# The order in which SyncE sends weights, the token order and its index loads in a routed mixture

### Which function is being tuned?

```python
x = attention(q, k, v)                    # 1536 rows of 512
expert_idx = np.argmax(logits, axis=1)    # first mixture: 8 experts
for e in range(8):
    mask = expert_idx == e
    h = np.maximum(x[mask] @ w1[e], 0.0)
    out[mask] = gate_w[mask, None] * (h @ w2[e])
x = out
for e in range(4):                        # second mixture
    h = np.maximum(x @ moe2_w1[e], 0.0)
    out2 += p[:, e:e + 1] * (h @ moe2_w2[e])
```

### What does the change do?

SyncE runs the weight loads of the two rounds after the second (numbers 3 and 4) from unrolled code, with the same waits for `split_done` as in the loop: one round ahead of the wait for the token order and its store, and one between the store and the index loads. The loop over the later rounds begins two rounds later.

```diff
-            for j in range(NQ):
-                sp.wait_ge(split_done, NQ + j + 1)
-                load_quarter(sp, 2, j, raw_ready)
+            def weights_of_round(p):
+
+                for j in range(NQ):
+                    sp.wait_ge(split_done, p * NQ + j + 1)
+                    load_quarter(sp, p + 1, j, raw_ready)
+
+            weights_of_round(1)
+            weights_of_round(2)
             sp.wait_ge(order_found, 1)
             sp.dma_start(tok_dram.rearrange("(t p) -> p t", p=P), tokd[:, :], allow_slow_non_contiguous=True).then_inc(tok_stored, 16)
+            weights_of_round(3)
             sp.wait_ge(tables_ready, 1)
             sp.wait_ge(tok_stored, 16)
             for c in range(E, CHUNKS):
...
             prev = sp.value_load(last_i[0:1, :], min_val=E - 2, max_val=CHUNKS - 2)
-            with sp.Fori(1, prev) as p:
+            with sp.Fori(3, prev) as p:
                 u = sp.value_load(own_i[0:1, bass.ds(p + 2, 1)], min_val=0, max_val=E - 1)
                 for j in range(NQ):
                     sp.wait_ge(split_done, p * NQ + (NQ + j + 1))
```

### What did one profiled run look like?

How to read it: one execution, slowest core, us unless ns; L and a number is a source line. 1 busy time by engine, 2 the same in 40 slices (tenths; PEclk the granted TensorE clock), 3 DMA queues, 4 the chain that set the end, 5 groups by cost and what they waited for, 6 DMA issues and landing times.

```text
span 872.8 us, 13838 instructions
## 1 busy us (share of the span) xinstructions
PE 837.8 (96%) x4897; PEld 708.8 (81%) x4897; DVE 281.3 (32%) x797; ACT 260.2 (30%) x576; POOL 292.1 (33%) x163
## 2 busy tenths in 40 slices
PE   8999969787999999999999999999999999999996
PEld 5666649787999999888888888888888888888884
DVE  5877765981222222121212121212121212121211
ACT  4888864333555554111111111111111111111110
POOL 1460012774999886200055000155000155010101
PEclk9999989998999999999999999999999999999998
DMA  4666731535866666100023000023000000010101
GB/s 174 227 234 233 254 118 29 170 53 162 291 209 195 196 197 188 49 0 1 1 74 118 1 0 0 0 76 117 1 0 0 0 0 0 1 48 0 48 0 48
DMA packets 28024, 76.67 MB, mean 88 GB/s; under 512 B 6600, under 2 KB 6984, under 8 KB 27984
## 3 DMA queue, kind: packets, MB, share of 16 engines
q1 hardware_dynamic: 25584, 68.30, 25.0%
q0 software_dynamic: 2400, 7.87, 2.9%
HBM read 69.85 MB, written 6.30 MB: 87 GB/s over the span
## 4 chain that ended last, share of the span: by engine, by line
PE 88%; DVE 5%; DMA 2%; issue 2%; ACT 1%; SPq 1%; POOL 0%; DVEq 0%; ACTq 0%
PE ps L1362 30%; PE ps L1369 30%; PE ps L1323 8%; PE ps L1309 8%; PE ps L1203 3%; PE ps L1215 3%; PE ps L1229 3%; PE ps L1151 1%; DMA token_of<-tokd 1%; PE ps L1243 1%; SPq L425 1%; PE ps L1298 1%; DMA raw<-wts 0%; ACT arena L520 0%; DVE x1T L1056 0%
## 5 line engine op out<-in xcount | busy, mean ns | idle before, releaser
L1362 PE MATMUL ps<-x2T,ring 128*128 (+1 forms) x1152 | 275.0, 389 | 0.0
L1369 PE MATMUL ps<-ring,h 128*128 128x512 f32 x1152 | 274.8, 389 | 0.0
L1369 PEld LDWEIGHTS ps<-ring,h 128*128 128x128 f32 x1152 | 216.3, 188 | 44.8
L1362 PEld LDWEIGHTS ps<-x2T,ring 128*128 128x128 f32 x1152 | 216.2, 188 | 44.7
L281 POOL TENSOR_TENSOR ring<-raw,ring 128x1024 fp32r<-128x1024 f32 x96 | 229.7, 2408 | 56.7 <-ACT ring L585 54.1
L1119 DVE SCALAR_TENSOR_TENSOR h<-ps,h 128x512 fp32r<-128x512 f32 x96 | 66.4, 692 | 398.2 <-ACT h L628 398.2
L628 ACT ACTIVATE h<-ps 128x512 fp32r<-128x512 f32 x96 | 57.5, 599 | 458.0 <-PE ps L1362 458.0
L498 POOL CAST ring<-raw 128x1024 fp32r<-128x1024 f32 x24 | 24.9, 1039 | 296.6 <-PE ps L1362 255.6
L1323 PE MATMUL ps<-hT,ring 128*128 128x256 f32 x768 | 105.7, 289 | 13.0 <-DVE hT L1061 11.4
L1323 PEld LDWEIGHTS ps<-hT,ring 128*128 128x128 f32 x768 | 98.2, 195 | 14.8 <-DVE hT L1061 7.7
L1309 PE MATMUL ps<-x1T,ring 128*128 (+1 forms) x768 | 102.5, 285 | 1.7 <-DVE x1T L1056 1.7
(11 more groups left out here) (155 smaller groups left out, 412.8 us busy)
## 6 DMA issues: line engine op xcount, KB each, us to landing
raw<-wts SPq DMA_DIRECT2D x96, 512.0 KB, 4.1
win<-qkv SPq DMA_DIRECT2D x32, 320.0 KB, 3.1
win<-qkv SPq DMA_DIRECT2D x8, 384.0 KB, 4.7
x_rows<-xrow SPq DMA_DIRECT2D x12, 256.0 KB, 3.1
xrow<-consts SPq DMA_DIRECT2D x1, 768.0 KB, 4.5
xg<-x_rows,idx_now POOLq DMA_INDIRECT x14, 4.9
result<-acc,tokd POOLq DMA_INDIRECT x12, 2.7
idx_all<-token_of SPq DMA_DIRECT2D x10, 0.5 KB, 2.0
```

The lines of the kernel that those rows point to most:

```text
L1362: ins = nc.tensor.matmul(ps[:, 4 + f % 2, :], w1(wp, f, k), x2T[:, xp * KD + k, bass.ds(g * 512, 512)], start=(k == 0 and n == 0), stop=(k ...
L1369: ins = nc.tensor.matmul(ps[:, t, :], h2[:, f % 2, hp_, t * P:t * P + P], w2(wp, f, 0, DM), start=(f == 0 and n == 0), stop=(f == KF - 1 a ...
```

### What were the times without the change?

| what | value |
| --- | --- |
| median of 3 runs | 873.78 us (873.02 to 875.21) |
| the profiled execution, span | 872.8 us |
| PE busy | 837.8 us (96%) |
| ACT, DVE, POOL busy | 260.2, 281.3, 292.1 us |
| weight quarters, `raw<-wts` | 96 loads, 512 KB, 4.1 us to landing |
| chain that ended last | PE 88%, DVE 5%, DMA 2%, issue 2% |

### Faster or slower?

Run time went down by 0.75%.

| what | before | after |
| --- | --- | --- |
| median of 4 runs, us | 873.4 (872.62 to 875.21) | 867.45 (866.29 to 868.41) |
| span of the profiled execution, us | 872.8 | 865.6 |
| PE busy, us | 837.8 | 837.1 |
| ratio, with its 95% interval | | 0.9925 (0.9913 to 0.9938) |

A forecast was written before the change was run, and what follows sets the result against it. The prediction took TensorE to set the end, starved by the weight queue. It took the 7.6 us delay off and counted nothing back: 873.78 - 7.6 = 866.2 us, 8 times in 10 between 864.5 and 869.5.

The forecast's parts named there:

- this path: SyncE's store (11.39 us) and index loads (8.16 us) hold the weights; ScalarE idles 11.93 us, TensorE waits 4.75 us.
- The gain of 7.59 us: Token transposes recur after 31.50 us in the disturbed round against 23.91 us undisturbed, so the delay is worth 7.59 us.
- I count nothing back: Store and index loads only move; the next round's loads, wanted about 223 us, cover an 11 us delay; no cost charged.
- The slower side: Store among weight loads takes twice 11.39 us, index issues hold the round after; two stalls, 881 us; slower 0.04.
- the whole hold-up of the weights: Eight quarters sent before the store as GpSimd frees buffers, the last about 201.5 us; ScalarE's wait should vanish.
- when the indices are needed: VectorE wants the indices only before its sixth loop round, after two more rounds of 23.91 us.

### Why was the prediction right?

**The main cause.** Before, SyncE could ask for the next round's weights only when the token order's store had landed and ten index loads had been issued. The first quarter left at 207.61 us; after the change it leaves at 177.96. ScalarE idled 11.93 us for it, and TensorE 4.75 us. These rows of the kernel before show how the one became the other:

```profile
199.09 0.38 ACT L565 ACTIVATE hT<-ps 128x256 fp32r<-128x256 f32 x1 [1.17 <-PE ps L1309]
200.32 1.60 PE L1309 MATMUL ps<-x1T,ring 128*128 x12
207.61 5.13 SPq L412 DMA_DIRECT2D raw<-wts  x8
207.96 0.60 PE L1298 MATMUL ps<-cst,xg 128*128 128x128 f32 x4
212.35 0.38 ACT L565 ACTIVATE hT<-ps 128x256 fp32r<-128x256 f32 x1
```

TensorE was not yet waiting for those weights itself. It waited for a hidden tile of the round that it was in, whose matmuls it had finished at 200.32 + 1.60 = 201.92 us. ScalarE's program has the cast of the next round's first quarter ahead of the ReLU of that tile, so the ReLU ran only at 212.35 us. With 2.69 us lost after the wait (last section) the round took 31.34 us instead of 23.90. The change takes 7.44 us out of that one round, and the span fell by 7.2 us (872.8 to 865.6). With the store sent twice in the old order, the weights went out 8.87 us later, and TensorE waited 8.88 us more: the place in SyncE's order is the cause. The prediction names this path but not the place of the ReLU in ScalarE's order; a kernel with the ReLU ahead of the cast was not run.

**The gain of 7.59 us.** The prediction priced the delay as the length of the disturbed round less that of an undisturbed one. That is right, with a small error of reading. It was the difference of two rounds taken from two views: a start from the timeline (204.65) and an end from the chain of waits (236.15), which shows the same token transposes (they prepare the next round's rows) 0.16 us later than the timeline (235.99). From one view it is 7.44 us. The medians fell by 873.4 - 867.45 = 5.95 us and the ratio gives 0.0075 x 873.4 = 6.6 us (5.4 to 7.6 by its interval). In the profiled executions 0.27 us had been lost before 204 us, ahead of the changed stretch; between 115 and 120 us the granted clock was 0.59 against 1.00 before, and between 120 and 125 us 0.50 against 0.75. The profiled execution of the kernel before was also not its median: a run's time is 1.8 to 2.0 us above its span in this record, so its 872.8 us stand for about 874.7 us (an estimate), 1.3 us above the median, whereas that of the kernel after (867.47 us) is at its median. Executions of one kernel alone lie 2.1 to 2.6 us apart, so the medians do not decide between 6 and 7.4 us.

**"I count nothing back".** The prediction charged nothing for the store and index loads that now come later. Right. After the change TensorE waits nowhere for weights between 176 and 330 us, and from the next round's transposes to the end nothing differs (7.17 us there, 7.2 us at the end). The store and the quarters behind it were slower (12.7 us for the store, 10.5 us median for the six quarters issued between 202 and 216 us, instead of 4.1), and that was covered by the round's time, as forecast.

**The slower side did not come.** It had the store take twice its time among the weights and hold the next round's weights. The store rose only from 11.39 to 12.7 us. Even with the weights issued straight behind the store, where they took 13.5 us (median) to land, the kernel took 866.38 us, because the first of them left at 185.29 us and was there just as ScalarE came to need it.

**What the argument left out.** It took the whole hold-up of the weights away and did not ask how much of it had to go. Before, TensorE worked on for 9.1 us after ScalarE had stopped (199.09 + 0.38 = 199.47 us, to the end of the transposes at 207.96 + 0.60 = 208.56 us), as its program makes the hidden tiles two ahead of the one that it projects. Not all of that is slack, since from ScalarE's restart to TensorE's another 1.91 us passed (211.40 to 213.31 us). What ScalarE may idle at no cost is 11.93 - 4.75 = 7.18 us, and with the store sent twice it comes to the same, 20.80 - 13.63 = 7.17 us. Therefore short idle times of ScalarE cost TensorE nothing: 3.81 us with the first half of the change alone (one round's weights ahead of the store, the next round's left behind the index loads: 867.31 us), and 3.27 us with the weights sent only when the store had landed and just the index loads put behind them (866.25 us). Each of these part changes gives what the whole gives within the measurement (ratios 0.9926 and 0.9917 against 0.9925); the second round of weights between the store and the index loads brings no time of its own with these inputs. The prediction was also loose on when the indices are needed: VectorE waits for them ahead of the round numbered 5, the fifth pass of its loop, not the sixth. After the change they were issued from 226.4 us, and no wait for them shows in VectorE's waits from 200 to 330 us.

### What carries over to other kernels?

In a queue that issues in program order, every wait is also a wait for all that stands behind it: put the transfers that the bottleneck will want soon ahead of a wait whose result is wanted late. The same holds for the engine in between: its wait for data of the next round also holds up its work for this one. Before sizing such a move, measure how long the supplier may idle before the bottleneck does (here the idle time of the one less that of the other, 7.2 us); only the part of the hold-up beyond that slack is to be won, and moving any piece large enough to get under it wins all of it. A rise in a transfer's time from issue to landing says nothing until it is set against the time at which it is wanted.

### What did the runs show of the hardware?

Two things had not been expected. A store of 7 KB in 4-byte elements took 9.75 to 12.7 us, and 512 KB loads behind it, where the median of all loads is 4.1 us, took 10.5 to 13.5 us (medians).

And the loss after TensorE's wait did not grow with the length of the wait. These are stretches at the same distance from the restart, in the kernel before (restart at 213.31 us) and in the kernel with the store twice (at 221.85 us): busy us and instructions of each engine, granted clock, DMA share, GB/s.

```profile
213.30:216.20 2.90, 2.89 (x13) 2.90 (x14) 1.02 (x2) 1.73 (x4) 2.90 (x2) 0.50 0.91 332
216.20:218.50 2.30, 2.30 (x15) 2.30 (x13) 1.09 (x2) 2.25 (x4) 2.30 (x2) 0.59 1.02 401
```

```profile
221.84:224.74 2.90, 2.89 (x13) 2.90 (x14) 1.02 (x2) 1.68 (x4) 2.90 (x2) 0.50 0.94 336
224.74:227.04 2.30, 2.30 (x21) 2.30 (x20) 1.08 (x2) 2.30 (x5) 2.30 (x2) 0.98 1.03 411
```

After 4.75 us without work, and after 13.63 us, TensorE restarted at a granted clock of 0.50 (1.2 GHz, the lower of the two levels), so that twelve matmuls that take 1.67 us in the kernel after, which has no wait there, took 2.92 us in both. In the kernel before the clock was mostly still at that level in the next 2.3 us (0.59); with the store twice it was 0.98, nearly all of it at 2.4 GHz. The earlier return won nothing. The round's loss beyond the wait itself was 31.34 - 23.90 - 4.75 = 2.69 us in the one and 40.22 - 23.90 - 13.63 = 2.69 us in the other. The fourth group of twelve matmuls shows why, by the chain of waits before and by the timeline with the store twice:

```profile
220.06 1.70 PE ps L1323 x12
```

```profile
228.61 1.69 PE L1325 MATMUL ps<-hT,ring 128*128 128x256 f32 x12 [0.89 <-DVE hT L1063]
```

It began 6.75 us after the restart in the one (220.06 - 213.31) and 6.76 us in the other (228.61 - 221.85); in the latter TensorE had been idle for 0.89 us before it. In both, VectorE finished the tile that this group needs 6.6 us after the restart (219.93 and 228.48 us). On the way to it ScalarE had waited for another quarter that came late (1.17 and 1.22 us), and VectorE had taken 1.59 us for a copy of indices that takes 0.16 us in the kernel after; what held up that copy stays open. So with the store twice it was the delivery of that tile that set the loss and not the clock: TensorE had caught up and waited. In the kernel before the two met within 0.1 us, so by these rows (an estimate) the lower clock alone cost next to nothing there.
